# Moving transposed probabilities out of PSUM whole instead of in halves

### Which function is being tuned?

```python
mask = q_bucket[:, :, :, None] == k_bucket[:, :, None, :]
scores = scale * np.matmul(q, k.transpose(0, 1, 3, 2))
scores = np.where(mask, scores, -1000000000.0)
scores = scores - np.max(scores, axis=-1, keepdims=True)
attn = np.exp(scores)
attn = attn / (np.sum(attn, axis=-1, keepdims=True) + 1e-09)
attn_out = np.matmul(attn, v)
# x: attention output as (1536, 512)
h = x @ w_in1;  g = h * np.tanh(log1p(exp(h)));  x = g @ w_out1
h = x @ w_in2;  g = P(h) / (Q(h) + 1e-6);        x = g @ w_out2
```

### What was edited?

Each tile's copy and subtraction become one instruction over both banks (2 x 384 columns). The semaphores `t_ok`, `pth_ok` and `ptl_ok` now count tiles instead of halves: the copy waits for all six transposes, the subtraction for the whole copy, and the next tile's first transpose for the whole subtraction.

```diff
 def transpose_probs(i, s, t):
                 if not (first(i, s) and t == 0):
-                    pe.wait_ge(ptl_ok, 2 * n - 1)
+                    pe.wait_ge(ptl_ok, n)
                 for o in range(2):
-                    if o == 1 and not (first(i, s) and t == 0):
-                        pe.wait_ge(ptl_ok, 2 * n)
                     for kt in range(OT):
                         z = tr(ps_t[:, o, kt * P:(kt + 1) * P], prob[:, t % 3, (o * OT + kt) * P:(o * OT + kt + 1) * P],
                                ident)
-                    z.then_inc(t_ok, 1)
+                z.then_inc(t_ok, 1)
 def probs_v(i, s, c, part):
-                    pe.wait_ge(ptl_ok, 2 * (h * QT + OT * (c + 1)))
+                    pe.wait_ge(ptl_ok, h * QT + OT * (c + 1))
 def exp(i, s, t):
-                    act.wait_ge(t_ok, 2 * n - 4)
+                    act.wait_ge(t_ok, n - 2)
 def high_probs(i, s, t):
-                for o in range(2):
-                    act.wait_ge(t_ok, 2 * (h * QT + t) + o + 1)
-                    fn(of_tile(pt_hi, t)[:, o, :], ps_t[:, o, 0:HALF], ACT.Copy).then_inc(pth_ok, 1)
+                act.wait_ge(t_ok, h * QT + t + 1)
+                fn(of_tile(pt_hi, t), ps_t[:, :, 0:HALF], ACT.Copy).then_inc(pth_ok, 1)
 def low_probs(i, s, t):
-                for o in range(2):
-                    dve.wait_ge(pth_ok, 2 * ((2 * i + s) * QT + t) + o + 1)
-                    tt(of_tile(pt_lo, t)[:, o, :], ps_t[:, o, 0:HALF], of_tile(pt_hi, t)[:, o, :].bitcast(F32),
-                       ALU.subtract).then_inc(ptl_ok, 1)
+                dve.wait_ge(pth_ok, (2 * i + s) * QT + t + 1)
+                tt(of_tile(pt_lo, t), ps_t[:, :, 0:HALF], of_tile(pt_hi, t).bitcast(F32),
+                   ALU.subtract).then_inc(ptl_ok, 1)
```

### What does the profiler show before the change?

One profiled execution on the slowest core, in us unless ns is written; L12 is line 12 of the kernel. 1 busy time (PEld: TensorE's weight loads), 2 busy tenths in 40 slices (PEclk: granted clock), 3 DMA queues, 4 the chain that ended last, 5 costly groups with the idle time before them and its releaser, 6 DMA issues.

```text
span 868.4 us, 15723 instructions
## 1 busy us (share of the span) xinstructions
PE 802.5 (92%) x4480; PEld 736.8 (85%) x4480; DVE 790.3 (91%) x995; ACT 689.1 (79%) x1407; POOL 648.7 (75%) x666
## 2 busy tenths in 40 slices
PE   4789888888888899999999999999899999999997
PEld 3677777777777898899999999998778899999995
DVE  3899899988999879999988988999999999999896
ACT  3899999999999967676757766679787887887875
POOL 2556676666666579999987987998997677677675
PEclk9999999999999999999999999999999999999999
DMA  3001021110211003300000000322110000000000
GB/s 115 29 28 53 28 79 39 39 51 27 79 39 37 0 14 110 99 23 2 2 0 0 0 1 1 87 75 82 49 49 6 32 1 9 28 0 0 36 0 36
DMA packets 30778, 30.08 MB, mean 35 GB/s; under 512 B 2448, under 2 KB 25104, under 8 KB 30736
## 3 DMA queue, kind: packets, MB, share of 16 engines
q1 hardware_dynamic: 30736, 29.57, 11.3%
HBM read 26.42 MB, written 3.15 MB: 34 GB/s over the span
## 4 chain that ended last, share of the span: by engine, by line
PE 42%; DVE 18%; POOL 15%; ACT 12%; issue 10%; DVEq 1%; ACTq 1%; DMA 0%; POOLq 0%; SPq 0%
DVE t_d L872 7%; PE bank L495 6%; PE bank L496 6%; PE bank L494 6%; ACT prob L579 4%; POOL t_u L979 4%; POOL t_g L982 3%; POOL g_lo L999 3%; PE bank L521 3%; PE bank L523 3%; PE bank L522 3%; ACT pt_hi L593 3%; PE bank L529 3%; PE bank L531 3%; PE bank L530 3%
## 5 line engine op out<-in xcount | busy, mean ns | idle before, releaser
L999 POOL TENSOR_TENSOR g_lo<-t_g,g_hi 128x384 fp32r<-128x384 f32 x128 | 132.0, 1032 | 71.8 <-ACT g_hi L694 71.7
L862 DVE RECIPROCAL t_d<-t_d 128x384 f32<-128x384 f32 x64 | 162.6, 2541 | 7.7 <-ACT t_d L673 7.6
L872 DVE RECIPROCAL t_d<-t_d 128x384 f32<-128x384 f32 x64 | 162.4, 2537 | 1.3 <-POOL t_d L991 1.3
L932 POOL TENSOR_SCALAR prob<-prob,rinv 128x768 f32<-128x768 f32 x96 | 87.1, 907 | 97.9 <-DVE rinv L790 97.8
L694 ACT ACTIVATE g_hi<-t_g 128x384 fp32r<-128x384 f32 x128 | 66.8, 522 | 55.4 <-DVE t_g L875 53.0
L496 PE MATMUL bank<-x_hi,w_b 128*128 (+1 forms) x320 | 107.9, 337 | 0.0
L495 PE MATMUL bank<-x_lo,w_b 128*128 (+1 forms) x320 | 107.9, 337 | 0.0
L494 PE MATMUL bank<-x_hi,w_b 128*128 (+1 forms) x320 | 107.9, 337 | 0.0
L795 DVE TENSOR_TENSOR pt_lo<-ps_t,pt_hi 128x384 fp32r<-128x384 f32 x192 | 97.7, 550 | 8.1 <-ACT pt_hi L593 6.7
L781 DVE TENSOR_REDUCE nmax<-ps_s 128x1 f32<-128x768 f32 x96 | 91.4, 952 | 6.7 <-PE ps_s L411 5.7
L424 PE MATMUL ps_t<-tab,prob 128*128 128x128 f32 x576 | 83.9, 278 | 10.6 <-DVE pt_lo L795 10.6
(11 more groups left out here) (128 smaller groups left out, 2437.4 us busy)
## 6 DMA issues: line engine op xcount, KB each, us to landing
w_raw<-moe_w_in_dram SPq DMA_DIRECT2D x32, 256.0 KB, 2.7
w_raw<-moe_w_out_dram SPq DMA_DIRECT2D x32, 256.0 KB, 2.6
q_raw<-q_dram SPq DMA_DIRECT2D x16, 192.0 KB, 2.4
k_raw<-k_dram SPq DMA_DIRECT2D x16, 192.0 KB, 2.5
v_raw<-v_dram SPq DMA_DIRECT2D x16, 192.0 KB, 3.4
out_dram<-w_raw SPq DMA_DIRECT2D x12, 256.0 KB, 2.1
tab<-table_dram SPq DMA_DIRECT2D x1, 193.0 KB, 2.5
pj<-proj_dram SPq DMA_DIRECT2D x2, 1.5 KB, 2.7
```

Of the source, the lines that this page charges most:

```text
L862: nc.vector.reciprocal(t_d[:, j, :], t_d[:, j, :]).then_inc(rc_ok, 1)
L872: nc.vector.reciprocal(t_d[:, j, :], t_d[:, j, :]).then_inc(rc_ok, 1)
L999: tt(g_lo[:, f % 4, :], t_g[:, f % 2, :], g_hi[:, f % 4, :].bitcast(F32), ALU.subtract).then_inc(gl_ok, 1)
```

### How long did it take before?

| what | value |
|---|---|
| median of 3 runs | 872.14 us (870.61 to 872.27) |
| span of the profiled execution | 868.4 us |
| TensorE matmul busy | 802.5 us (92%) |
| VectorE busy | 790.3 us (91%) |
| ScalarE busy | 689.1 us (79%) |
| GpSimd busy | 648.7 us (75%) |
| low part (L795, VectorE) | 192 instructions, 97.7 us |
| high part (L593, ScalarE) | 192 instructions, 84.2 us |
| transposes (L424, TensorE) | 576 instructions, 83.9 us |

### What was expected?

ScalarE was taken to bound attention; 0.65 us lost per head, perhaps 0.2 us at a neighbour, less about 0.25 us given back, made 0.6 us x 16 = 10 us slower: 881.5 us, range 872 to 892.

### Faster or slower?

Run time went up by 1.3%.

The changed kernel takes 882.95 us (882.07 to 884.19) against 872.11 us of the kernel before, a ratio of 1.013 with a 95% interval of 1.0115 to 1.0145. It is 10.8 us slower. The profiled execution has a span of 880.0 us, 11.6 us more than before. Both kernels' times lie in two groups some 1.6 us apart (870.6 and about 872.2 us before, 882.1 and about 884.0 us after), and group against group the change costs 11.5 and 11.8 us, so the 10.8 us between the medians is a little low.

What follows compares the result with a forecast made beforehand.

Steps and rivals of the forecast that it cites:

- ScalarE bounds attention: In attention's 16 heads of six tiles, ScalarE was taken as the limit: busy 113.47 of 120 us, VectorE 108.87, TensorE 104.94.
- Little is saved by the wide instructions: Per tile, one whole copy gains ScalarE next to nothing; one whole subtraction saves VectorE 0.07 us, 0.95 instead of 1.02 us.
- gave back 0.25 us a head: Cheaper VectorE passes and fewer hand-overs were to return about 0.25 us of each head's loss.
- the ring: Transposes, copy, subtraction, next transposes through one PSUM buffer: 2.8 us whole, against a tile every 3.0 us.
- The loss sits at the tile behind VectorE's rounding of the next head's keys: At that tile the copy ends later, costing ScalarE 0.65 us once per head; a neighbouring tile may lose 0.2 us.
- These two tiles are all: Only the tile behind the key rounding (0.65 us) and a neighbour (0.2 us) lose; other ScalarE work hides most tiles' ring.
- 0.6 us a head, times 16: Losses less savings sum to 0.6 us in each of attention's 16 heads, 10 us slower in all.
- The way to the other side: Waits fall into ScalarE's slack elsewhere in the head, VectorE's 0.07 us x 96 shows: 866 us; chance of faster 0.14.

### Why was the prediction right, and where its sizes were off?

The forecast was 881.5 us, and the measured time is 882.95 us. The change made the kernel 10.8 us slower because its three hand-overs became whole: with a single PSUM buffer for the transposed tile, transposes, copy and subtraction no longer overlap by halves, and ScalarE, the fullest engine of attention, now waits longer for the transposes. With only the hand-overs made whole and the instructions left in halves the kernel took 888.3 us, 17.4 us more than the kernel before on the same chip. Making the instructions wide as well gave some 6 us of that back (5.4 us between the two times, 6.6 us with each taken less the kernel before on its own chip).

- **ScalarE bounds attention.** The waits bear this out. It was busy 113.5 of 120 us before. Its waits for the transposes rose from 6.1 to 18.1 us in the stretch from 60 to 300 us. A head (six tiles) took 18.12 us before and 18.70 us after. Divided by the heads in that stretch (240 us by either), the waits are 0.46 and 1.41 us a head. The 0.95 us more, less six copies that are each 0.06 us cheaper (0.87 us a pair, 0.81 us whole), gives 0.59 us; the measured head grew by 0.58 us, so these two terms account for it.
- **Little is saved by the wide instructions.** Right for VectorE: the whole subtraction was put at 0.95 us and took 0.96 us. Wrong for ScalarE, which was to gain next to nothing: the whole copy was put at 0.90 us after an exponential of the same width, and it took 0.81 us, while the pair takes 0.87 us nearly everywhere and 0.95 us, the figure that the forecast started from, only at the tile that waits. The forecast gave back 0.25 us a head for VectorE and the hand-overs; measured are 0.36 us for six copies of ScalarE. The Trainium skill (Perfetto Trace Analysis, Optimizing Scalar/DVE Operations) gives a data-access overhead per instruction, as engine-busy time, of about 51 ns for ScalarE on PSUM, near the 0.06 us that one instruction fewer saved here, and of about 125 ns for VectorE on PSUM. Of that the pair here gave back 0.06 us when joined (1.02 us as a pair, 0.96 us whole).
- **One turn through the buffer, the ring of transposes, copy, subtraction and next transposes: 2.8 us forecast against a tile every 3.0 us.** It measured 2.89 us at the end of attention: transposes 0.86, copy 0.82, subtraction 0.97 us, and 0.24 us of hand-overs, which had been put at 0.15 us.
- **The loss sits at the tile behind VectorE's rounding of the next head's keys, 0.65 us once per head, with 0.2 us at a neighbour.** The first place was right, the sizes were not. That tile is tile 0 of a head. Its copy came 0.80 us later after the start of the subtraction (1.99 us instead of 1.19 us), but ScalarE also reached it 0.36 us later, so that its wait grew by 0.44 us, from 0.32 to 0.76 us. (The forecast's own sum gives 0.60 us and not 0.65 us, since a copy of 0.90 us from 206.0 us ends at 206.90 us.) The neighbours lost more than 0.2 us: at tile 5, where the timeline showed no wait before, there are 0.38 to 0.44 us in every head. In every second head the waits grew by 0.39 us at tile 1 and by 0.29 us at tile 0. Tile 5 has a different cause: its transposes come late since TensorE has score matmuls ahead of them, and the copy used to start before they ended.
- **Which hand-over costs.** With the copy alone made to wait for all transposes the kernel lost 5.9 us; with the transposes alone made to wait for the whole subtraction it lost 6.9 us; with the subtraction alone made to wait for the whole copy 2.9 us.
- **These two tiles are all.** No. With the subtraction ahead of tiles 5 and 0 and the copy of those two tiles in halves and the rest whole, the kernel was still 5.4 us slower than before: the copy of tile 1 still waited 0.79 us in every second head, and the last heads stayed slow.
- **0.6 us a head, times 16.** Thirteen steady heads gave 0.58 us each, 7.6 us. That agreement is in part luck: the loss at tile 0 was put too high, and the neighbours' losses and ScalarE's saving too low, and these errors cancel. The end of attention, where nothing is left to hide the ring, gave 4.1 us in one piece instead of the 1.8 us that three shares of 0.6 us make. With only the last two heads made whole the kernel lost 4.3 us. This term of the sum was too small, and no other error made up for it: 9.6 us forecast (called 10 us there), 11.5 us between the two profiled executions, 10.8 us between the medians.
- **The way to the other side** (the waits fall into slack, and VectorE's savings show) did not come: the VectorE time saved, 97.7 - 91.9 = 5.8 us, stands beside 32.3 us of idle time ahead of the subtractions, nearly all of it for the copy, up from 8.1 us.

The same section of the Trainium skill says that larger operations "can improve throughput if the engine is saturated", and that where ScalarE or VectorE aren't saturated but cause bubbles on other engines, breaking up instructions may let work complete sooner. Here both showed on the same instructions although ScalarE was close to full (113.5 of 120 us): some 6 us for the first, 17.4 us for the second. What decided tile by tile was whether ScalarE reached its copy after the transposes were done. In the kernel that came out fastest, 869.4 us against 871.6 us before (ratio 0.9974 to 0.9992), the copy is whole only for tiles 2, 3 and 4 of the first fourteen heads, where ScalarE shows no wait, and the subtraction is in halves throughout. Some 0.9 us of these 2.2 us is the kernel's own; the rest is how the executions of both happened to fall into two groups of times. Making tile 1's copy whole too turned the gain into a loss of 3.8 us: there ScalarE already waited 0.43 us in every second head before.

A second buffer for the transposed tiles, which would take the ring apart, was not tried: the scores, the transposed tile, the attention output and the preparation rounds hold all eight PSUM banks.

### What carries over to other kernels?

Before two half-tile instructions are joined, add up the turn of the buffer that they share, whole: where that sum is near the time per tile, as here (2.89 us against 3.0 us), the halves are what keeps it hidden, and the 0.06 us per instruction didn't pay for them. Join only where the engine arrives after its producer is done, look up that wait tile by tile and in more than one head, since heads can differ, and expect that mending one wait uncovers the next. Stretches at the end of a stage, where the work that hid the ring is gone, need a term of their own.

### What did the runs show beyond what was expected?

- A copy of 128x768 from two PSUM banks took ScalarE 0.813 us, less than the exponential of the same width, 0.897 us in the same run.
- One whole hand-over costs about as much as two: making the subtraction whole, which makes the hand-overs ahead of it and behind it whole, gave +7.9 us, and the whole hand-over from subtraction to transposes by itself +6.9 us.
- The steady heads come in two kinds, in turn: ScalarE waits for the transposes of tile 0 in one (0.32 us before, 0.76 us after) and mainly for those of tile 1 in the other (0.43 and 0.80 us).
- ScalarE's share of busy time fell by 4 points (113.5 to 108.2 of 120 us) in a kernel that is slower by ScalarE's waits. The share alone would read as relief.
